# Attention on one core: k and b, v and u stacked on 64 rows, in four PSUM banks

## The chip, the cores and the metric

One core of a Trainium2 chip runs the whole program in one launch. The metric is the device time of one execution in microseconds. TensorE (PE) multiplies, VectorE (DVE), ScalarE (ACT) and GpSimd (POOL) work on SBUF, the first two of them also on PSUM, and SyncE (SP) issues the DMAs.

## The reference

Inputs r, k, v, w, a, b are 4 batches x 8 heads x 768 steps x 40, fp32. For every batch and head a 40 x 40 state runs over the steps:

```
y[t]  = r[t] @ state
Sa    = state @ a[t]
state = state * w[t] - outer(Sa, b[t]) + outer(v[t], k[t])
```

y, as 3072 tokens of 320 numbers, goes through two feed-forward stages: `(sigmoid(x @ w_gate) * (x @ w_val)) @ w_out` with 1536 inner columns, and `h = x @ w_in; (h * sigmoid(1.702 h)) @ w_out` with 2048. The change touches only the recurrence.

## The kernel before

`attention` cuts the 768 steps into 24 chunks of C = 32. Four batches of 32 steps lie on the 128 partitions; heads lie along the columns. Within a chunk the recurrence becomes small matrix products and one triangular solve of 32 x 32 for each of the 32 batch-heads; the state goes from chunk to chunk.

Every engine runs the same loop, `for c in SLOTS`, written out in full (no loop on the chip), and works in slot c on several chunks: chunk c itself (`real(c)`), the next one (`nxt`), and the chunk eight ahead (`ca = c + LEAD`), for which the triangular matrix and a turned copy of a are made early, since POOL solves four chunks' triangles at a time over four slots (`substitute`, L107 and before; semaphores `turned`, `solved`). For the first four chunks VectorE does the second half of the solve. The order on each engine is written by hand; semaphores couple the engines.

TensorE's slot, in order (line: what):
- L279, L285: p = scores of k against a, times v, plus a times state (pe_p); L293: the state turned (pe_st); L306: u = solve times p (pe_u);
- L315: k times v, and L331: b times u, summed in PSUM as the state's gain (pe_z). These are two of the four pairs that the change speaks of: the same product with (k, v) and with (b, u), 32 rows each;
- `turn_heads` (L246): k, u, r, v, a, b are transposed to have head dims on the partitions;
- `triangle` (L255): scores k.a and b.a, r.u and r.v, each 32 small matmuls;
- L371: y of the slot before turned for the store; L381: the decay of a whole chunk, picked;
- L401 and L408: y = r times state, plus scores times v (with k), plus scores times u (with b) (pe_y).

ScalarE copies the transposes out of PSUM; VectorE masks the scores (L497, L509, L512, L524), adds and decays the state (L488, L494), makes the cumulated decays of the chunk ten ahead (L503 to L519) and their reciprocal `winv` (L482), and writes y (L544). POOL scales a by `wex` and b, k by `winv` (L200, L203). SP issues the loads, per batch of 32 rows: w, a, b, k four DMAs each, r and v eight each, and two stores, in this order and each under the wait for the buffer's last reader (L118, L120, L125, L126). PSUM has eight banks, and attention uses all of them.

Of the kernel before, what the change touches and what calls it, by code (L numbers as in the profile page):

```python
def attention(nc, ctx, r, k, v, w, a, b, x_t, ahead):
    import concourse.bass as bass
# [6 lines left out]
    C = 32  # L9
# [4 lines left out]
    LEAD = 2 * G  # L14
    Z, J = 2, H // 2
# [11 lines left out]
    def sem(name):  # L27
        return ctx.enter_context(nc.semaphore(name))

    RING = dict(w=3, a=4, b=KEPT, k=KEPT, v=4, r=3)  # L30
    nat = {x: sb(f"nat_{x}", [T, n, H, D if x == "w" else HW]) for x, n in RING.items()}
    WEX, WIN, WCN = KEPT, 3, LEAD + 2
    w_turn, prod, first = (sb(n, [T, FB, C + 1]) for n in ("w_turn", "prod", "first"))
    wex = sb("wex", [T, WEX, HD])
    winc = sb("winc", [T, WIN, HD])
    winv = sb("winv", [T, 2, HD])
    wc = sb("wc", [W2, WCN, B * J])
    at = sb("at", [W2, LEAD, J * T])
    bt, kt, vt, ut = (sb(n, [W2, J * T]) for n in ("bt", "kt", "vt", "ut"))
    rt = sb("rt", [W2, 2, J * T])  # L40
    lkt = sb("lkt", [T, H, C])
    svt = sb("svt", [T, 2, H, C])
    sut = sb("sut", [T, H, C])
    state = sb("state", [W2, 2, B, J, HW])
    turned_state = sb("turned_state", [W2, B * 2, Z, D])
    p_nat = sb("p_nat", [T, HD])
    u_nat = sb("u_nat", [T, H, HW])
# [7 lines left out]
    pick = sb("pick", [T, B])  # L55
    mask, minus = sb("mask", [T, C]), sb("minus", [T, C])
    ps = ctx.enter_context(nc.psum_tensor("ps", [T, 8, 512], F32))
    BA, BB, BC, BD = 4, 5, 6, 7

    ld = {x: [sem(f"ld_{x}{i}") for i in range(3 if x in "bk" else n)] for x, n in RING.items()}  # L60
    consts, cleared, steps, late_steps = sem("consts"), sem("cleared"), sem("steps"), sem("late_steps")
    w_turned, scanned, wex_out, winc_out, winv_out = (sem(n) for n in ("w_turned", "scanned", "wex_out", "winc_out", "winv_out"))
    a_scaled, b_scaled, k_scaled = (sem(n) for n in ("a_scaled", "b_scaled", "k_scaled"))
    pe_ta, pe_tb, pe_tk, pe_tr, pe_tv, pe_tu = (sem("pe_t" + x) for x in "abkrvu")
    pe_lk, pe_lb, pe_sv, pe_su, pe_p, pe_u, pe_z, pe_st, pe_y, pe_x, pe_wc = (
        sem("pe_" + n) for n in ("lk", "lb", "sv", "su", "p", "u", "z", "st", "y", "x", "wc"))
    at_out, bt_out, kt_out, rt_out, vt_out, ut_out = (sem(f"{x}t_out") for x in "abkrvu")
    lk_out, lb_out, sv_out, su_out = (sem(n + "_out") for n in ("lk", "lb", "sv", "su"))
    p_out, u_out, st_out, y_out, x_out, wc_out = (sem(n + "_out") for n in ("p", "u", "st", "y", "x", "wc"))
    s_added, s_done = sem("s_added"), sem("s_done")  # L70
    turned, solved, xt_out = sem("turned"), sem("solved"), sem("xt_out")
    stored = [sem(f"stored{i}") for i in range(2)]

    drams = dict(w=w, a=a, b=b, k=k, v=v, r=r)
    SLOTS = range(-(LEAD + 5), NC + 2)
# [7 lines left out]

    def apart(h):
        return h % Q * 2 + h // Q
# [4 lines left out]
    def loaded(eng, x, c):  # L90
        s = ld[x]
        eng.wait_ge(s[c % len(s)], (32 if x in "rv" else 16) * B * (c // len(s) + 1))
# [17 lines left out]
    def _(sp):  # L110
        def load(x, c):
            s = ld[x]
            for i in range(B):
                dst = nat[x][i * C:(i + 1) * C, c % RING[x], :, 0:D]
                src = drams[x][i, :, c * C:(c + 1) * C].rearrange("h t d -> t h d")
                if x in "rv":
                    for y in range(Y):
                        sp.dma_start(dst[:, y::2], src[:, y * Q:(y + 1) * Q]).then_inc(s[c % len(s)], 16)  # L118
                else:
                    sp.dma_start(dst, src).then_inc(s[c % len(s)], 16)  # L120
# [6 lines left out]

        for c in SLOTS:
            n = c + LEAD + 4
            if real(n):  # L130
                upto(sp, w_turned, n - 2)
                load("w", n)
            n = c + LEAD + 3
            if real(n):
                upto(sp, pe_ta, n - 3)
                load("a", n)
                upto(sp, pe_y, n - KEPT + 1)
                upto(sp, b_scaled, n - 2)
                load("b", n)
                upto(sp, k_scaled, n - 2)  # L140
                load("k", n)
            n = c + 3
            if real(n):
                upto(sp, pe_tr, n - 2)
                load("r", n)
                upto(sp, pe_z, n - 3)
                load("v", n)
# [10 lines left out]
    def _(pool):  # L158
        g = nc.gpsimd

        for x in "abkrv":
            g.memset(nat[x][:, :, :, D:], 0.0)
        g.memset(u_nat[:, :, D:], 0.0)
        g.memset(state[:], 0.0)
        g.memset(w_turn[:, :, 0:1], 0.0)
        g.memset(first[:], 0.0).then_inc(steps, 1)
        pool.wait_ge(steps, 1)
        g.memset(first[:, :, 0:1], 1.0)
# [3 lines left out]
        g.memset(minus[:], -1.0).then_inc(steps, 1)  # L172
        pool.wait_ge(steps, 2)
# [4 lines left out]
                        pattern=[[-C, B]], channel_multiplier=1).then_inc(steps, 1)  # L178
        MADE = 3 + B
        for i in range(B):  # L180
            pool.wait_ge(steps, 3 + i)
            rows = slice(i * C, (i + 1) * C)
            g.affine_select(out=mask[rows], in_=mask[rows], compare_op=ALU.is_gt, fill=0.0, base=0,
                            pattern=[[1, C]], channel_multiplier=-1)
            g.affine_select(out=minus[rows], in_=minus[rows], compare_op=ALU.is_gt, fill=0.0, base=0,
                            pattern=[[1, C]], channel_multiplier=-1).then_inc(steps, 1)
        pool.wait_ge(steps, MADE)
        pool.sem_inc(consts, 1)
        STEPS = 1 + 2 * (C - 2)
        PER = (C - 2 + G - 1) // G  # L190

        def by_head(t):
            return t.rearrange("p (h e) -> p h e", e=D)

        def scale(x, c):
            t = nat[x][:, c % RING[x], :, 0:D]
            loaded(pool, x, c)
            if x == "a":
                pool.wait_ge(wex_out, c + 1)
                g.tensor_tensor(t, t, by_head(wex[:, c % WEX]), ALU.mult).then_inc(a_scaled, 1)  # L200
            else:
                pool.wait_ge(winv_out, c + 1)
                g.tensor_tensor(t, t, by_head(winv[:, c % 2]), ALU.mult).then_inc(b_scaled if x == "b" else k_scaled, 1)  # L203

        for c in SLOTS:
# [4 lines left out]
            if inverts:  # L210
# [6 lines left out]
                js = list(range(1, SHARED if n == 0 else C - 1))[part * PER:(part + 1) * PER]  # L217
                substitute(g, ws[:, n % 2], tmp, own, steps, js[0:PER // 2])
            if real(c + LEAD + 1):
                for x in "abk":  # L220
                    scale(x, c + LEAD + 1)
# [10 lines left out]
    def _(pe):  # L232
# [3 lines left out]
        def rows64(i):  # L236
            return slice(64 * i, 64 * i + D)

        def rows32(i):
            return slice(C * i, C * (i + 1))  # L240

        def turn_heads(t, bank, done):

            cols = flat(t)
            for i in range(J):
                ins = turn(ps[0:W2, bank, i * T:(i + 1) * T], cols[:, i * 2 * HW:i * 2 * HW + W2], ident[:])  # L246
            ins.then_inc(done, 1)

        def triangle(bank, lhs, rhs, done):

            for i in range(J):
                for q in range(B):
                    for z in range(2):
                        cols = slice(i * T + q * C, i * T + (q + 1) * C)
                        ins = mm(ps[rows32(q), bank + z, i * C:(i + 1) * C], lhs[rows64(z), cols], rhs[rows64(z), cols], start=True, stop=True)  # L255
            ins.then_inc(done, 1)
# [6 lines left out]
        for c in SLOTS:  # L263
            nxt, ca = c + 1, c + LEAD
            if real(c):
                kn, vn = nat["k"][:, c % RING["k"]], nat["v"][:, c % RING["v"]]
                bn = nat["b"][:, c % RING["b"]]
                st = state[:, c % 2]

                upto(pe, lk_out, c + 1)  # L270
                upto(pe, s_added, c)
                upto(pe, x_out, c - 1)
                upto(pe, wc_out, ca)
                for j in range(J):
                    for z in range(Z):
                        for q in range(B):
                            rows = rows32(q)
                            h = 2 * j + z
                            mm(ps[rows, z, j * HW:j * HW + D], lkt[rows, h], vn[rows, apart(h), 0:D], start=j == 0, stop=False, skip_group_check=True)  # L279

                upto(pe, s_done, c)
                for j in range(J):
                    for q in range(B):
                        for z in range(Z):
                            ins = mm(ps[rows32(q), z, j * HW:j * HW + D], at[rows64(z), c % LEAD, j * T + q * C:j * T + (q + 1) * C],  # L285
                                     st[rows64(z), q, turned_pair(j), 0:D], start=False, stop=True, skip_group_check=True)
# [3 lines left out]
                for q in range(B):  # L290
                    for i in range(2):
                        at0 = (q * 2 + i) * T
                        ins = turn(ps[0:W2, BC + at0 // 512, at0 % 512:at0 % 512 + W2],  # L293
                                   flat(st[:, q])[:, i * 2 * HW:i * 2 * HW + W2], ident[0:W2, 0:W2])
                ins.then_inc(pe_st, 1)

                upto(pe, p_out, c + 1)
                upto(pe, lb_out, ca)
                if ca >= NC:
                    upto(pe, ut_out, c)  # L300
                pe.wait_ge(xt_out, c // G + 1)
                m0 = c % G * H
# [884 lines left out]
```

## Time and profile before

| | |
|---|---|
| time, median of 3 runs | 1436.24 us (1436.24 to 1437.35) |
| profiled execution, its span | 1451.41 us, 1449.7 us |
| PE busy, matmuls | 1206.5 us (83%), 23304 |
| DVE, ACT, POOL busy | 499.1, 368.9, 385.9 us |
| instructions | 51203 |
| DMA | 60.22 MB, 191580 packets |

Attention takes the first half: the last y is written at 689.4 us, and the first feed-forward stage's first matmul starts at 700.6 us. In the page's 40 slices of the span, PE is 6 to 7 tenths busy in that half at a granted clock of 5 to 6 tenths, and 9 tenths busy at full clock after it. A row of a group gives busy time, mean duration and the idle time before; a row of a timeline gives start, duration and count, and in brackets the idle time before it with what ended it ("issue": nothing that the profile shows).

### The profile page before, as it was taken

How to read it: one execution, taken by the hardware profiler on the slowest of the kernel's cores; microseconds unless marked ns; L12 is line 12 of the kernel's file. 1: busy time of each engine (PE TensorE's matmuls, PEld its weight loads, DVE VectorE, ACT ScalarE, POOL GpSimd, SP SyncE). 2: the span in 40 equal slices, each digit the busy share in tenths (PEclk: the TensorE clock that was granted, in tenths of full speed). 3: DMA queues.
4: the chain of work that ended last, by engine and by line, in shares of the span. 5: the costliest groups of instructions: out<-in, count | busy, mean ns of one | idle time of the engine just before them, and what ended most of it. 6: DMA issues, size and time to landing. Idle time of an engine off the chain costs nothing. (4 is left out here: it accounts for less than half of the span.)

```text
span 1449.7 us, 51203 instructions
## 1 busy us (share of the span) xinstructions
PE 1206.5 (83%) x23304; PEld 1035.2 (71%) x23304; DVE 499.1 (34%) x720; ACT 368.9 (25%) x652; POOL 385.9 (27%) x522
## 2 busy tenths in 40 slices
PE   3337677777777867777799999999999999999998
PEld 2226566666666756666588888888887999999997
DVE  7543233233343121111443222222324444344343
ACT  1112122121221212111342222222223333333332
POOL 5636335344344271000467001010102301011000
PEclk9998656566566655565799999999999999999999
DMA  5543333333421111100333010100102111010000
GB/s 76 78 59 51 55 54 55 57 48 50 89 45 31 22 28 22 27 14 14 98 104 117 22 40 5 35 18 0 58 0 77 41 41 40 0 40 18 0 18 18
DMA packets 191580, 60.22 MB, mean 42 GB/s; under 512 B 162849, under 2 KB 184865, under 8 KB 191393
## 3 DMA queue, kind: packets, MB, share of 16 engines
q1 hardware_dynamic: 191392, 57.34, 19.4%
q8 instruction: 164, 2.69, 0.8%
q14 instruction: 24, 0.19, 0.0%
HBM read 45.48 MB, written 11.80 MB: 40 GB/s over the span
## 5 line engine op out<-in xcount | busy, mean ns | idle before, releaser
L579 POOL CAST x_a<-x_in 128x1536 f32 (+1 forms) x12 | 18.0, 1502 | 534.6 <-PE ps_s L1040 158.3
L898 DVE TENSOR_TENSOR h<-sig,ps_m 128x512 f32<-128x512 f32 x72 | 49.5, 687 | 214.3 <-PE ps_m L803 214.3
L1021 PE MATMUL ps_s<-wo_hi,g_lo 128*128 128x320 f32 x384 | 118.7, 309 | 0.0
L1020 PE MATMUL ps_s<-wo_lo,g_hi 128*128 128x320 f32 x384 | 118.5, 309 | 0.0
L1019 PE MATMUL ps_s<-wo_hi,g_hi 128*128 128x320 f32 x384 | 118.2, 308 | 0.0
L1105 DVE TENSOR_TENSOR g<-sig,ps_s 128x512 f32<-128x512 f32 x96 | 65.9, 687 | 134.1 <-ACT sig L1083 134.1
L107 POOL TENSOR_TENSOR ws<-ws,tmp 128x58 f32<-128x58 f32 (+10 forms) x167 | 97.0, 581 | 13.1
L1093 DVE TENSOR_TENSOR g_lo<-g,g_hi 128x512 fp32r<-128x512 f32 x96 | 74.6, 777 | 65.9 <-ACT g_hi L1067 65.9
L1083 ACT ACTIVATE sig<-ps_s 128x512 f32<-128x512 f32 x96 | 57.5, 599 | 147.7 <-PE ps_s L1040 147.7
L488 DVE TENSOR_TENSOR state<-state,ps 104x320 f32<-104x320 f32 x48 | 21.2, 483 | 195.2 <-PE ps L331 195.2
L104 POOL TENSOR_TENSOR tmp<-ws 128x58 f32<-128x58 f32 (+10 forms) x167 | 85.2, 510 | 11.8
L879 DVE TENSOR_TENSOR h_lo<-h,h_hi 128x512 fp32r<-128x512 f32 x72 | 64.2, 892 | 53.3 <-ACT h_hi L834 53.3
L859 ACT ACTIVATE sig<-ps_m 128x512 f32<-128x512 f32 x72 | 43.1, 598 | 151.7 <-PE ps_m L803 151.7
L420 ACT COPY p_nat<-ps 128x320 f32<-128x320 f32 x24 | 10.2, 425 | 280.3 <-PE ps L285 280.3
L1036 PE MATMUL ps_s<-x_a,wi_hi 128*128 (+1 forms) x192 | 75.7, 394 | 3.2 <-PEq L1161 3.2
L1067 ACT CAST g_hi<-g 128x512 fp32r<-128x512 f32 x96 | 59.6, 620 | 68.8 <-DVE g L1105 68.0
L1037 PE MATMUL ps_s<-x_l,wi_hi 128*128 (+1 forms) x192 | 75.8, 395 | 0.0
L1019 PEld LDWEIGHTS ps_s<-wo_hi,g_hi 128*128 128x128 f32 x384 | 72.1, 188 | 3.7
L1020 PEld LDWEIGHTS ps_s<-wo_lo,g_hi 128*128 128x128 f32 x384 | 72.1, 188 | 3.7
L1038 PE MATMUL ps_s<-x_a,wi_lo 128*128 (+1 forms) x192 | 74.7, 389 | 0.0
L834 ACT CAST h_hi<-h 128x512 fp32r<-128x512 f32 x72 | 44.6, 620 | 111.9 <-DVE h L898 111.9
L1021 PEld LDWEIGHTS ps_s<-wo_hi,g_lo 128*128 128x128 f32 x384 | 72.1, 188 | 0.0
(154 smaller groups left out, 2734.9 us busy)
## 6 DMA issues: line engine op xcount, KB each, us to landing
x_in<-x_t SPq DMA_DIRECT2D x12, 512.0 KB, 4.1
stage<-moe_w_out_dram SPq DMA_DIRECT2D x14, 320.0 KB, 3.2
nat_w<-w_dram SPq DMA_DIRECT2D x96, 40.0 KB, 2.2
nat_a<-a_dram SPq DMA_DIRECT2D x96, 40.0 KB, 2.3
nat_b<-b_dram SPq DMA_DIRECT2D x96, 40.0 KB, 2.2
nat_k<-k_dram SPq DMA_DIRECT2D x96, 40.0 KB, 2.3
nat_r<-r_dram SPq DMA_DIRECT2D x192, 20.0 KB, 2.0
nat_v<-v_dram SPq DMA_DIRECT2D x192, 20.0 KB, 1.9
```

Source lines behind the costliest of these rows:

```text
L104: engine.tensor_tensor(tmp[:, 0:below, 0:j], ws[:, j + 1:C, j:j + 1].to_broadcast([T, below, j]), ws[:, j:j + 1, 0:j].to_broadcast([T, bel ...
L107: engine.tensor_tensor(ws[:, j + 1:C, 0:j], ws[:, j + 1:C, 0:j], tmp[:, 0:below, 0:j], ALU.add).then_inc(step, 1)
L879: vec.tensor_tensor(h_lo[:, f % 2], h[:, f % 2], h_hi[:, f % 2].bitcast(F32), ALU.subtract).then_inc(s["lo_done"], 1)
L1019: mm(acc, g_hi[:, f % HB, rows], wo_hi[:, f], start=(f == 0), stop=False)
L1020: mm(acc, g_hi[:, f % HB, rows], wo_lo[:, f], start=False, stop=False)
L1021: ins = mm(acc, g_lo[:, f % HB, rows], wo_hi[:, f], start=False, stop=(f == NF - 1))
L1036: mm(h, wi_hi[:, k, cols], xa[k], start=(k == 0), stop=False)
L1037: mm(h, wi_hi[:, k, cols], xl[k], start=False, stop=False)
L1038: mm(h, wi_lo[:, k, cols], xa[k], start=False, stop=False)
L1067: nc.scalar.copy(g_hi[:, f % HB], g[:, f % 2]).then_inc(s["hi_done"], 1)
L1093: nc.vector.tensor_tensor(g_lo[:, f % HB], g[:, f % 2], g_hi[:, f % HB].bitcast(F32), ALU.subtract).then_inc(s["lo_done"], 1)
L1105: nc.vector.tensor_tensor(g[:, f % 2], sig[:, f % 2], ps[:, f % HB], ALU.mult).then_inc(s["g_done"], 1)
```

## The change

`attention` alone is rewritten. k and b of a batch share one tile, `nat_kb`: 64 rows hold k's 32 steps and b's 32 steps of one batch, two such halves lie on the 128 partitions, and `BP = 2` pairs of batches lie along the columns. `k_rows(i)` and `b_rows(i)` name the 32 rows of batch i; for batches 2 and 3 k and b change places. v and u share `wide_vu` likewise. Each pair of groups (scores against a; state's gain; scores against r; scores times v and u) becomes one group of 64-row tiles. The scores against a, masked, are kept in `lkt` for eight chunks; ScalarE copies b's part with a minus sign into the solve's input `lc`. `winv` is spread to the rows of k and b by eight more DMAs per chunk; the scaled pair is widened to 64 columns a head by ScalarE (`wide_kb`), as a last step of the slot before. SP's loads of r and v come two and one slots later than before. Attention uses PSUM banks 0 to 3 (X0, X1, Y0, Y1), and each is written and read several times in a slot.

```diff
+    BP = B // 2
+    nat_kb = sb("nat_kb", [T, KEPT, BP, HD])
+    wide_kb = sb("wide_kb", [T, BP, H, HW])
+    nat_v = sb("nat_v", [T, 3, BP, H, D])
+    wide_vu = sb("wide_vu", [T, BP, H, HW])
+    X0, X1, Y0, Y1 = 0, 1, 2, 3
+    def k_rows(i):
+        return quarter(i % 2 * 2 + i // 2)
+    def b_rows(i):
+        return quarter(i % 2 * 2 + 1 - i // 2)
...
     # SP, after w and a
+                upto(sp, kb_scaled, n - 2)
+                for i in range(B):
+                    sp.dma_start(by_head(nat_kb[k_rows(i), n % KEPT, i // 2]), steps_of(k, i, n)).then_inc(ld_kb[n % 3], 16)
+                    sp.dma_start(by_head(nat_kb[b_rows(i), n % KEPT, i // 2]), steps_of(b, i, n)).then_inc(ld_kb[n % 3], 16)
...
     # SP, after r and v
+            n = c + LEAD + 1
+            if real(n):
+                sp.wait_ge(winv_out, n + 1)
+                upto(sp, kb_scaled, n)
+                for i in range(B):
+                    for rows in (k_rows(i), b_rows(i)):
+                        sp.dma_start(winv_kb[rows, i // 2], winv[quarter(i), n % 2]).then_inc(spread, 16)
...
     # POOL
+        def scale_kb(c):
+            t = flat(nat_kb[:, c % KEPT])
+            loaded(pool, ld_kb, 2 * B, c)
+            pool.wait_ge(spread, 16 * 2 * B * (c + 1))
+            g.tensor_tensor(t, t, flat(winv_kb[:]), ALU.mult).then_inc(kb_scaled, 1)
...
     # TensorE: p, state turned, u, a turned, kb turned, then
+                pe.wait_ge(vu_out, c + 1)
+                upto(pe, at_out, ca + 1)
                 for j in range(J):
+                    for i in range(BP):
+                        for o in range(2):
+                            for z in range(Z):
+                                h, col = 2 * j + z, (i * J + turned_pair(j)) * HW
+                                ins = mm(ps[part(z), X0 + o, col:col + D], head(kb[half(o), i], h), wide_vu[half(o), i, apart(h), 0:D], start=True, stop=True)
+                ins.then_inc(pe_z, 1)
...
     # then kb.a scores, vu and r turned, y turned, decay, r.vu scores, y
...
     # ScalarE, the last step of slot c
+            n = ca + 1
+            if real(n):
+                act.wait_ge(kb_scaled, n + 1)
+                upto(act, pe_kbt, n)
+                copy(wide_kb[:, :, :, 0:D], nat_kb[:, n % KEPT].rearrange("p i (h e) -> p i h e", e=D)).then_inc(kb_wide, 1)
...
     # VectorE
+                dve.wait_ge(pe_u, c + 1)
+                loaded(dve, ld_v, 2 * B, c)
+                for i in range(BP):
+                    ins = vec.scalar_tensor_tensor(wide_vu[:, i, :, 0:D], ps[:, X0].rearrange("p (h e) -> p h e", e=HW)[:, :, 0:D], take_u[:, i:i + 1],
+                                                   nat_v[:, c % 3, i], ALU.mult, ALU.add)
+                ins.then_inc(vu_out, 1)
```

## Rows read from the trace of the kernel before

**Rows 1.** Busy time by stretch: stretch, length, busy us (instructions) by engine, clock, DMA.
```profile
core 0: us, PE busy (x) PEld busy (x) DVE busy (x) ACT busy (x) POOL busy (x), PEclk, DMA share, GB/s
300.00:400.00 100.00, 72.93 (x3112) 62.74 (x3113) 32.98 (x50) 19.27 (x40) 43.02 (x73) 0.60 0.35 64
```

**Rows 2.** TensorE's timeline from 333 to 338 us: start, us, line, operation, count.
```profile
333.97 1.08 PE L408 MATMUL ps<-nat_k,svt 32*32 32x40 f32 x52 [1.85 <-issue]
334.80 0.26 PE L408 MATMUL ps<-nat_b,sut 32*32 32x40 f32 x1
334.86 0.27 PE L408 MATMUL ps<-nat_k,svt 32*32 32x40 f32 x2
334.86 1.26 PE L408 MATMUL ps<-nat_b,sut 32*32 32x40 f32 x61
335.89 0.24 PE L279 MATMUL ps<-nat_v,lkt 32*32 32x40 f32 x1
335.92 0.27 PE L408 MATMUL ps<-nat_b,sut 32*32 32x40 f32 x2
335.93 0.39 PE L279 MATMUL ps<-nat_v,lkt 32*32 32x40 f32 x8
337.75 1.15 PE L279 MATMUL ps<-nat_v,lkt 32*32 32x40 f32 x55 [1.43 <-issue]
```

**Rows 3.** DMA queue of instructions (packets, MB, share): 100:690, 560:640, 5:75 us.
```profile
q8 instruction: 147, 2.41, 1.8%
...
q8 instruction: 21, 0.34, 1.9%
...
q8 instruction: 5, 0.08, 0.5%
```

**Rows 4.** Groups by line and shape, TensorE.
```profile
L408 PE MATMUL ps<-nat_b,sut 32*32 32x40 f32 x1536 | 35.5, 263 | 17.0 <-issue 17.0
L315 PE MATMUL ps<-nat_v,nat_k 32*40 32x40 f32 x1536 | 25.8, 266 | 4.3 <-issue 4.3
```

**Rows 5.** VectorE's timeline, y of chunks 0, 15 and 23.
```profile
129.34 0.49 DVE L544 TENSOR_TENSOR y_nat<-ps,wex 128x320 f32<-128x320 f32 x1 [6.00 <-PE ps L408]
...
518.11 0.49 DVE L544 TENSOR_TENSOR y_nat<-ps,wex 128x320 f32<-128x320 f32 x1 [4.60 <-PE ps L408]
...
689.36 0.49 DVE L544 TENSOR_TENSOR y_nat<-ps,wex 128x320 f32<-128x320 f32 x1 [5.01 <-PE ps L408]
```

**Rows 6.** SP queue's timeline in the lead-in.
```profile
18.54 1.93 SPq L120 DMA_DIRECT2D nat_w<-w_dram  x4
```

**Rows 7.** SP queue's timeline: a slot's first DMAs, the next slot's, a pause.
```profile
189.47 2.68 SPq L120 DMA_DIRECT2D nat_w<-w_dram  x4
...
212.31 3.21 SPq L120 DMA_DIRECT2D nat_w<-w_dram  x4
...
330.42 3.24 SPq L120 DMA_DIRECT2D nat_a<-a_dram  x4
336.23 1.79 SPq L120 DMA_DIRECT2D nat_b<-b_dram  x4
```

**Rows 8.** TensorE's timeline from 590 us.
```profile
590.24 1.29 PE L306 MATMUL ps<-p_nat,xt 32*32 32x40 f32 x64
591.46 0.97 PE L315 MATMUL ps<-nat_v,nat_k 32*40 32x40 f32 x64
```

**Rows 9.** DMA issues of the whole span: count, KB each, us to landing.
```profile
nat_k<-k_dram SPq DMA_DIRECT2D x96, 40.0 KB, 2.3
```

**Rows 10.** Groups by line and shape, the other engines.
```profile
L203 POOL TENSOR_TENSOR nat_k<-nat_k,winv 128x320 f32<-128x320 f32 x24 | 21.7, 905 | 4.9 <-DMA nat_k<-k_dram 4.9
L488 DVE TENSOR_TENSOR state<-state,ps 104x320 f32<-104x320 f32 x48 | 21.2, 483 | 195.2 <-PE ps L331 195.2
L437 ACT COPY vt<-ps 104x512 f32<-104x512 f32 x24 | 14.1, 589 | 7.4 <-PE ps L246 7.4
```

**Rows 11.** VectorE's timeline: its share of the first solve, first and last.
```profile
96.59 0.36 DVE L104 TENSOR_TENSOR xt<-ws 128x234 f32<-128x234 f32 x1
...
106.58 1.25 DVE L539 STREAM_TRANSPOSE xt<-ws 128x1024 f32<-128x1024 f32 x1
```

More of the change, by code:

```diff
@@ L64, in attention @@
[L64 to L69, printed above, removed]
+    a_scaled, kb_scaled, kb_wide = (sem(n) for n in ("a_scaled", "kb_scaled", "kb_wide"))
@@ L70, in attention @@
+    pe_at, pe_kbt, pe_rt, pe_vut, pe_lkb, pe_svu, pe_p, pe_u, pe_z, pe_st, pe_y, pe_x, pe_wc = (
+        sem("pe_" + n) for n in ("at", "kbt", "rt", "vut", "lkb", "svu", "p", "u", "z", "st", "y", "x", "wc"))
+    at_out, kbt_out, rt_out, vut_out, lkb_out, svu_out, p_out, vu_out, st_out, y_out, x_out, wc_out = (
+        sem(n + "_out") for n in ("at", "kbt", "rt", "vut", "lkb", "svu", "p", "vu", "st", "y", "x", "wc"))
+    pe_rs = sem("pe_rs")
     s_added, s_done = sem("s_added"), sem("s_done")
-    turned, solved, xt_out = sem("turned"), sem("solved"), sem("xt_out")
+    lc_out, turned, solved, xt_out = sem("lc_out"), sem("turned"), sem("solved"), sem("xt_out")
@@ L110, in _, with steps_of, by_head @@
     def _(sp):
[L111 to L120, printed above, removed]
+        def steps_of(x, i, c):
+            return x[i, :, c * C:(c + 1) * C].rearrange("h t d -> t h d")
+        def by_head(t):
+            return t.rearrange("p (h d) -> p h d", d=D)
         def store(c):
@@ L159, in _ @@
         g = nc.gpsimd
[L161 to L168, printed above, removed]
         g.memset(ident[:], 0.0)
@@ L274, in _ @@
                 for j in range(J):
                     for z in range(Z):
[L276 to L279, printed above, removed]
+                        for i in range(B):
+                            mm(ps[b_rows(i), X0 + z, j * HW:j * HW + D], lk[k_rows(i), z, i // 2 * J + j], vn[k_rows(i), i // 2, apart(2 * j + z)],
+                               start=j == 0, stop=False, skip_group_check=True)
@@ L287, in _ @@
                 ins.then_inc(pe_p, 1)
                 upto(pe, y_out, c)
[L290 to L294, printed above, removed]
+                if c == 0:
+                    upto(pe, wc_out, ca)
+                    upto(pe, lkb_out, ca)
@@ L295, in _ @@
+                for i in range(2 * B):
+                    ins = turn(ps[0:W2, Y0 + i // 4, i % 4 * T:i % 4 * T + W2], flat(state[:, i // 2])[:, i % 2 * 2 * HW:i % 2 * 2 * HW + W2], ident[0:W2, 0:W2])
                 ins.then_inc(pe_st, 1)
[L297 to L300, printed above, removed]
+                pe.wait_ge(p_out, c + 1)
                 pe.wait_ge(xt_out, c // G + 1)
-                m0 = c % G * H
@@ L303, in _ @@
                 for h in range(H):
-                    for q in range(B):
-                        rows = rows32(q)
-                        ins = mm(ps[rows, BA, apart(h) * HW:apart(h) * HW + D], xt[rows, c // G % 2, :, m0 + h], head(p_nat[rows], h), start=True, stop=True)
+                    for i in range(B):
+                        ins = mm(ps[b_rows(i), X0, apart(h) * HW:apart(h) * HW + D], xt[b_rows(i), c // G % 2, :, c % G * H + h], head(p_nat[b_rows(i)], h),
+                                 start=True, stop=True)
@@ new lines, in _ @@
+            if real(ca):
+                pe.wait_ge(kbt_out, ca + 1)
+                pe.wait_ge(at_out, ca + 1)
+                for j in range(J):
+                    for i in range(BP):
+                        for o in range(2):
+                            for z in range(Z):
+                                col, b0 = (i * J + j) * C, j * T + (2 * i + o) * C
+                                ins = mm(ps[half(o), Y0 + z, col:col + C], kbt[part(z), i, j * T + 64 * o:j * T + 64 * o + 64], at[part(z), ca % LEAD, b0:b0 + C],
+                                         start=True, stop=True)
+                ins.then_inc(pe_lkb, 1)
@@ new lines, in _ @@
+            if real(c):
+                pe.wait_ge(s_added, c + 1)
+                for i in range(BP):
+                    ins = turn_heads(wide_vu[:, i], X0 + i)
+                ins.then_inc(pe_vut, 1)
+                loaded(pe, ld_r, 2 * B, c)
+                upto(pe, lkb_out, ca + 1)
+                pe.wait_ge(st_out, c + 1)
+                turn_heads(nat_r[:, c % 2], Y0).then_inc(pe_rt, 1)
+            if real(c - 1):
+                pe.wait_ge(y_out, c)
+                upto(pe, lkb_out, ca + 1)
+                upto(pe, st_out, c + 1)
@@ new lines, in _ @@
+                    for i in range(BP):
+                        for o in range(2):
+                            for y in range(Y):
+                                col, b0 = (i * Q + q) * C, q * T + (2 * i + o) * C
+                                ins = mm(ps[half(o), X0 + y, col:col + C], vut[part(y), i, q * T + 64 * o:q * T + 64 * o + 64], rt[part(y), b0:b0 + C],
+                                         start=True, stop=True)
+                ins.then_inc(pe_svu, 1)
+                upto(pe, x_out, c)
@@ new lines, in _ @@
+                upto(pe, wc_out, ca + 1)
+                for y in range(Y):
+                    for q in range(Q):
+                        for i in range(B):
+                            ins = mm(ps[quarter(i), Y0 + y, q * HW:q * HW + D], rt[part(y), q * T + i * C:q * T + (i + 1) * C],
+                                     turned_state[part(y), (i % 2 * 2 + i // 2) * 2 + q // 2, q % 2], start=q == 0, stop=False, skip_group_check=True)
+                ins.then_inc(pe_rs, 1)
+                pe.wait_ge(svu_out, c + 1)
@@ L410, in _ @@
+                pe.wait_ge(pe_rs, c + 1)
+                for y in range(Y):
+                    for q in range(Q):
+                        for i in range(B):
+                            rows = half(i % 2)
+                            ins = mm(ps[quarter(i), Y0 + y, q * HW:q * HW + D], svu[rows, y, i // 2 * Q + q], head(kb[rows, i // 2], y * Q + q),
+                                     start=False, stop=True, skip_group_check=True)
                 ins.then_inc(pe_y, 1)
@@ new lines, in _ @@
+                dve.wait_ge(pe_z, c + 1)
+                upto(dve, s_done, c)
+                now = state[:].rearrange("p i j e -> p (i j) e")[:, :, 0:D]
+                vec.tensor_tensor(now, now, ps[0:W2, X0:X0 + 2].rearrange("p o (m e) -> p (o m) e", e=HW)[:, :, 0:D], ALU.add).then_inc(s_added, 1)
+            if real(ca):
+                dve.wait_ge(pe_lkb, ca + 1)
+                upto(dve, lc_out, ca - LEAD + 1)
+                vec.tensor_tensor(lkt[:, ca % LEAD], scores(Y0), masks, ALU.mult).then_inc(lkb_out, 1)
@@ L498, in _ @@
             n = ca + 2
             if real(n):
-                loaded(dve, "w", n)
+                loaded(dve, ld_w, B, n)
                 upto(dve, scanned, n)
-                vec.transpose(w_turn[:, :, 1:], blocks(nat["w"][:, n % 3].rearrange("p h e -> p (h e)"))).then_inc(w_turned, 1)
+                vec.transpose(w_turn[:, :, 1:], blocks(nat_w[:, n % 3])).then_inc(w_turned, 1)
                 dve.wait_ge(w_turned, n + 1)
```

369 lines of the change are left out of this document (152 added, 217 removed).

## The prediction

> **What bounds the kernel now.** I read the busy time by stretch first. In the middle of attention TensorE is busy for 72.93 of 100 us at a granted clock of 0.60 of 2.4 GHz, between its two levels [rows 1]; 27 us of 100 are idle, so the question is what ends the idle time. TensorE's timeline answers it: the reader sees idle times of 1.4 to 1.9 us that end by "issue" (no semaphore, no DMA), and the matmuls between two of them, 52 + 1 + 2 + 61 + 1 + 2 + 8, make 127 [rows 2]. Then the DMA view: a queue named "instruction" moves blocks of 16 KB, 147 of them from 100 to 690 us (one per 4.01 us) and 21 from 560 to 640 us (one per 3.81 us) [rows 3]. A matmul here is two instructions (a weight load and a matmul), so 127 of them are one block if an instruction has 64 bytes. I read this as: TensorE runs a straight program faster than its code arrives, and its pace is one block of 127 pairs per 4 us.
>
> The count confirms it. A loop of 32 matmuls in the source leaves 64 pairs (1536 in 24 slots [rows 4]); a transpose leaves one. A slot has twelve such groups (768), 24 head transposes, 8 of the state, 3 of y and 16 for the decay: 819 pairs, 6.45 blocks, 25.9 us at 4.01. y_nat comes every (518.1 - 129.3) / 15 = 25.9 us [rows 5]. From slot 16 the look-ahead work (4 for a, 4 for b, 64 for their scores, 16 for the decay) is gone: 731 pairs, 5.76 blocks, 21.9 us at 3.81, against (689.4 - 518.1) / 8 = 21.4 us. So executing pairs is not what costs, fetching them is.
>
> The view of SP's queue shows the next limit. In the lead-in four loads take 1.93 us, 0.4825 each, back to back [rows 6]. In a loaded slot 34 DMAs run from 189.47 to 212.31 without a pause, 0.672 each [rows 7]: 16.4 us of issue and 6.4 us more, 1.0 us for each of the 6.4 code blocks that arrive meanwhile. Around 334 us SP pauses for 2.57 us only [rows 7]. Issuing loads is the second bound, close under the first.
>
> **The change, part by part.** *Matmuls.* b with k and u with v on 64 rows merge eight groups into four: 256 pairs go per slot. 64 x 8 + 4 (a) + 8 (kb) + 8 (vu) + 4 (r) + 8 (state) + 3 + 16 = 563 pairs, 4.43 blocks: 17.8 us per slot by fetch, and 471 pairs, 3.71 blocks, 14.1 us in the last eight. No row shows a 64 x 64 tile. Bounds for 64 pairs: 0.97 us (the L315 group, 32 rows by 40 columns) and 1.29 us (the L306 group, 32 by 32 [rows 8]); I take 1.0, by the wider tile, and either is hidden under the fetch; a group of 64 rows could also be quicker than both, which the fetch would swallow.
>
> *SP's queue.* It loses nothing: w, a, k, b are 4 DMAs each, r and v 8 each, the stores 2. It gains 8 per slot, the spreading of winv to the rows of k and b: 42 instead of 34. No row shows a DMA from SBUF to SBUF; I bound its issue by 0.43 (a store) and 0.672, and take 0.4825, the nearest many rows. A full slot of SP is then 42 x 0.4825 + 4.43 x 1.0 = 24.7 us, more than TensorE's 17.8: SP's queue becomes the bound as long as it loads look-ahead data. SP waits for pe_y, vu_out, pe_rt and w_turned, all of the slot before; with TensorE waiting for SP these are some 10 us old, so they cost nothing; that cover is gone if TensorE needs over 24 us.
>
> *The new wait.* Slot c's spread lands (2.3 us, as a load [rows 9]), POOL scales 640 columns (two of 0.905 [rows 10]), ScalarE widens them (about 0.75, by L437's 0.589 for 512 columns): 4.9 us after SP ends slot c. This widening is ScalarE's last instruction of slot c, and p_nat of slot c + 1 is queued behind it, and TensorE's u group behind that. So TensorE does the p and state groups, then stands until SP's end + 4.9 us, then needs 0.4 us for p_nat and 427 pairs (3.36 blocks, 13.5 us) to y: y(c+1) = SP's end of slot c + 18.8 us. Add the p and state groups of the next slot (about 4 us): 22.8, just under 24.7. Every fourth slot VectorE's y_nat also waits behind POOL's solve, which now ends after the spread; some 5 us, taken back within the slot by that slack.
>
> *Lead-in.* By the loop bounds 276 DMAs come before SP's slot 0 (196 up to the same place before): 0.8 + 276 x 0.4825 = 134 us, and about 10 fetches (736 pairs of TensorE's own are 6; other engines as in the row of 5 to 75 us [rows 3]) make 144. POOL's first solve is now after the spread, so VectorE's share (96.59 to 106.58, and 1.25 for the turn [rows 11]) follows at 148: u of slot 0 at 159, y(0) at 172 against 129.3. This is the loss.
>
> *Four banks.* With no look-ahead work to fill them, the last slots show waits: for vu (two operations like L488's 0.483 [rows 10]), for the state's addition (as much), for vut (1024 columns, two of 0.589, less the 1.4 us of r and x turns): 2.3 us. If they fall wholly under fetches a slot is 14.1 us, if not at all 16.4; I take 16, because a block's stall and a wait seldom coincide.
>
> *Other edits* cost nothing while SP or fetch is late: VectorE's masks get twice as wide but four become two; ScalarE adds four small copies to lc and the widening (some 3 us) and loses two copies; POOL scales the same columns; the memsets move from POOL to VectorE.
>
> **The sum.** SP from slot 0 to 14: 2 x 40 + 10 x 42 + 38 + 2 x 26 = 590 DMAs, 284.7 us, and 15 x 4.43 fetches, 66.5 us: SP ends slot 14 at 495.2. y(15) = 514.0 (518.1 before). Eight slots of 16: y(23) = 642.0, against 689.4: 47.4 us less. What follows is untouched. The profiled execution (1451.4 us) would be 1404; it lies 15.2 us above the median shown, 1436.24, and I take the difference from that: 1389 us.
>
> The Trainium skill ("Runtime: NRT & Kernel Launch", section "Instruction fetch mechanics") says that code is fetched in 16 KiB blocks and that this is mostly hidden, since dispatch is slower than the fill. The block size agrees with [rows 3]; "hidden" does not agree with idle times at each 127th pair [rows 2], though no row shows the cause by name. If the rule held the change would be worth the execution of its pairs alone, rival 2.
>
> **Rivals.** *1. SP is not held by fetches* (fewer of them, fewer collisions): 590 x 0.4825 = 284.7, y(23) = 144 + 284.7 + 18.8 + 128 = 575.5, 114 less: 1322. For it: the lead-in's even 1.93 us. Against: 0.672 in every loaded slot. 10%.
>
> *2. The idle time is not code fetch:* only the execution of 256 pairs goes, about 4 x 0.95 = 3.8 us per slot, so slots are 22 us of TensorE where SP allows, 18 at the end, and slots 13 and 14 (16.9 by SP) 5 longer: 8 x 2 + 2 x 5 = 26 more than the sum, 1415. Against: counts agree twice with the pace. 10%.
>
> *3. SP's queue costs more than the merge saves* (the other side). Place: SP, slots 0 to 14. It decides from 590 x = 689.4 - 128 - 18.8 - 144, x = 0.676 us per DMA; 0.672 is what a loaded slot shows now. If the excess goes with DMAs and not with fetches, the change is a draw; at 0.70 (SBUF as source adding its part) it is 14 us slower: 1450. For it: the row itself. Against: the excess is absent where few blocks arrive [rows 3, 6]. 15% slower, 4% a draw.
>
> *4. The merge doesn't merge:* a 64-row fp32 matmul left four pairs instead of two. Then slots stay 25.9 and 21.4 and the lead-in's 43 us are lost: 1479. Against: 40-row and 32-row groups both leave two. 2%.
>
> **How the numbers follow.** Forecast 59%: 1389, its own range 1360 to 1416 (0.55 to 0.64 per DMA). Faster is forecast and rivals 1 and 2, 79%; a draw 4%; slower 17%. A difference under 0.2% (3 us) could not be told from none. The range takes in rival 1 and stops short of the draw: 1320 to 1432.
>
> **What would show it.** Right: some 563 pairs a slot; SP back to back until about 495 us at 0.58 to 0.60 per DMA; TensorE idle before the u group on p_nat, that on the widening, that on POOL, that on the spread; y(0) near 172, y(15) near 514, then 16 us apart. Wrong: SP pausing in slots 2 to 12 (TensorE or a chain is the bound); more than 0.676 per DMA; idle time that stays without blocks of 127; last slots over 18 us.

## The result and the profile after

The change made the kernel slower: 1455.32 us, median of 4 runs (1453.2 to 1465.36), beside 1436.80 us for the kernel before on the same chip. The ratio is 1.014, 95% interval 1.0098 to 1.0181. The profiled execution took 1465.36 us (span 1463.6), and every number of the trace below is of that one.

TensorE has less to do, as forecast. The page of after, then busy time by stretch and the queue of instructions of the whole span:

```profile
PE 1139.3 (78%) x17160; PEld 984.4 (67%) x17160; DVE 510.1 (35%) x703; ACT 425.5 (29%) x700; POOL 376.7 (26%) x489
...
q8 instruction: 116, 1.90, 0.6%
```
```profile
300.00:400.00 100.00, 55.06 (x2140) 48.36 (x2141) 34.63 (x47) 27.84 (x47) 39.71 (x66) 0.69 0.34 60
```

23304 matmuls became 17160, and 24 slots x 256 is 6144, all of the difference. The whole span fetched 116 blocks of code instead of 164: the 48 that are gone are 6144 pairs at 128 a block. In the stretch of [rows 1] TensorE is now busy for 55 us of 100 where it was busy for 73. Its idle time by "issue" fell from 27.0 to 14.1 us there, and 31.0 us of waits for other engines came in. When y of chunks 0, 15 and 23 is written stands in VectorE's timeline (to be read beside [rows 5]); what TensorE waits for, and what is waited for behind it, in the waits of 200 to 500 us (us in total, times, longest):

```profile
182.87 0.49 DVE L561 TENSOR_TENSOR y_nat<-ps,wex 128x320 f32<-128x320 f32 x1 [2.86 <-PE ps L415]
...
555.86 0.45 DVE L561 TENSOR_TENSOR y_nat<-ps,wex 128x320 f32<-128x320 f32 x1
...
699.45 0.49 DVE L561 TENSOR_TENSOR y_nat<-ps,wex 128x320 f32<-128x320 f32 x1 [1.82 <-PE ps L415]
```
```profile
POOL nat_kb L227 <- DMA winv_kb<-winv: 180.0, 12, 20.5
...
ACT wide_kb L465 <- POOL nat_kb L227: 137.3, 11, 19.5
...
PE ps L317 <- ACT p_nat L428: 46.2, 8, 8.9
...
PE ps L310 <- DVE y_nat L561: 36.7, 3, 16.9
```

y(0) comes 53.5 us later than before, y(15) 37.7 later, y(23) 10.1 later. From y(23) to the first feed-forward matmul it is 11.25 us (11.24 before). The two feed-forward stages, which the change does not touch, take 753.0 us here, 749.1 before and 751.0 in the first experiment's run below; that difference is between executions. So the whole question lies in attention: the slots do get shorter, but they do not win back what the lead-in loses.

In the slots it is SP that POOL waits for. SP's timeline of one loaded slot and the start of the next, and then all of SP's waits from 150 to 535 us:

```profile
251.98 5.68 SPq L177 DMA_DIRECT2D winv_kb<-winv  x8
257.70 0.58 SPq L137 DMA_DIRECT2D x_t<-x_turn  x1
258.32 0.50 SPq L138 DMA_DIRECT2D x_t<-x_turn  x1
258.87 2.22 SPq L145 DMA_DIRECT2D nat_w<-w_dram  x4
...
277.86 6.27 SPq L177 DMA_DIRECT2D winv_kb<-winv  x8
```
```profile
SPq L161 <- PE ps L272: 1.8, 1, 1.8
SPq L154 <- PE ps L415: 1.4, 1, 1.4
SPq L177 <- DVE winv L498: 0.3, 1, 0.3
SPq L169 <- DVE wide_vu L506: 0.2, 1, 0.2
SPq L137 <- ACT x_turn L447: 0.2, 1, 0.2
```

SP waits for 3.9 us in 385: it issues almost without a pause. The chain that hangs on it is seen from one end of the spread (277.86 + 6.27 = 284.13) on, in the timelines of POOL, ScalarE and TensorE:

```profile
285.54 1.53 POOL L227 TENSOR_TENSOR nat_kb<-nat_kb,winv_kb 128x640 f32<-128x640 f32 x1 [19.38 <-DMA winv_kb<-winv]
287.10 0.73 ACT L465 COPY wide_kb<-nat_kb 128x640 f32<-128x640 f32 x1 [9.99 <-POOL nat_kb L227]
287.73 0.42 ACT L428 COPY p_nat<-ps 128x320 f32<-128x320 f32 x1
288.20 1.29 PE L317 MATMUL ps<-p_nat,xt 32*32 32x40 f32 x64 [4.19 <-ACT p_nat L428]
```

Scaling, widening, p_nat and the u group follow each other within 0.1 us, and TensorE has stood for 4.19 us.

### The profile page after: what moved, and what is told of

Same layout as the page of the kernel before. It is cut to its first block and busy times, and to the rows that moved or that the text cites. A ratio compares the mean times of both kernels' runs of the same rounds, so it can differ in the third digit from the quotient of the medians.

```text
span 1463.6 us, 39162 instructions
## 1 busy us (share of the span) xinstructions
PE 1139.3 (78%) x17160; PEld 984.4 (67%) x17160; DVE 510.1 (35%) x703; ACT 425.5 (29%) x700; POOL 376.7 (26%) x489
## 3 DMA queue, kind: packets, MB, share of 16 engines
q1 hardware_dynamic: 200608, 65.22, 20.6%
## 5 line engine op out<-in xcount | busy, mean ns | idle before, releaser
L227 POOL TENSOR_TENSOR nat_kb<-nat_kb,winv_kb 128x640 f32<-128x640 f32 x24 | 36.8, 1532 | 307.9 <-DMA winv_kb<-winv 288.4
L272 PE MATMUL ps<-ident,wide_kb 128*104 128x128 f32 x192 | 42.6, 397 | 72.2 <-ACT wide_kb L465 72.2
L317 PE MATMUL ps<-p_nat,xt 32*32 32x40 f32 x1536 | 32.0, 263 | 72.5 <-ACT p_nat L428 49.6
L272 PEld LDWEIGHTS ps<-ident,wide_kb 128*104 128x104 f32 x192 | 36.7, 198 | 76.0 <-ACT wide_kb L465 75.5
L317 PEld LDWEIGHTS ps<-p_nat,xt 32*32 32x32 f32 x1536 | 27.8, 159 | 79.9 <-ACT p_nat L428 52.7
L506 DVE SCALAR_TENSOR_TENSOR wide_vu<-ps,take_u,nat_v 128x320 f32<-128x320 f32 x48 | 24.1, 545 | 152.3 <-PE ps L317 152.3
```

The costliest lines, as they stand in the source:

```text
L317: ins = mm(ps[b_rows(i), X0, apart(h) * HW:apart(h) * HW + D], xt[b_rows(i), c // G % 2, :, c % G * H + h], head(p_nat[b_rows(i)], h), sta ...
```

## The experiments

S is the theory that SP's queue of DMAs sets a slot's length; T that TensorE's code or the new chain of waits does. Ratios are to the kernel before on the same chip.

**The spread taken off SP** (after, with VectorE copying `winv` to the rows; everything else of the change stays).

```diff
...
-                for i in range(B):
-                    for rows in (k_rows(i), b_rows(i)):
-                        sp.dma_start(winv_kb[rows, i // 2], winv[quarter(i), n % 2]).then_inc(spread, 16)
...
+                for i in range(B):
+                    for rows in (k_rows(i), b_rows(i)):
+                        ins = vec.tensor_copy(winv_kb[rows, i // 2], winv[quarter(i), n % 2])
+                ins.then_inc(spread, 1)
...
```

> The changed kernel with the eight spreading DMAs of a slot replaced by eight VectorE copies of 32 x 320. Theory S (SP's queue sets the pace of the lead-in and of slots 0 to 14): SP goes from 42 to 34 DMAs a slot, 34 x 0.4825 + 4.4 fetches x 1.0 = 20.8 us instead of 26.3, and from 276 to 204 before slot 0; y(0) near 139 instead of 182.9, y(15) near 430 instead of 555.9, last y near 574, time about 1330 us. Rival T (the slot's chain through TensorE, ScalarE and POOL is the bound and SP only looks full): slots stay near 25 us, only the lead-in gains, about 1415 us.

Measured: 1334.14 us, ratio 0.9235 (0.9203 to 0.9268). Eight transfers a slot are the difference between a loss of 1.4% and a gain of 7.7%. y(0) is at 127.6 us (139 forecast), y(15) at 428.5 (430 forecast), and the slots take 20.1 us on the mean instead of 24.9. VectorE's timeline shows the copies, 3.31 us for the eight of this slot (2.63 to 5.49 over all slots), and behind it stands the busy time of a loaded stretch:

```profile
305.13 0.49 DVE L559 TENSOR_TENSOR y_nat<-ps,wex 128x320 f32<-128x320 f32 x1 [2.49 <-PE ps L407]
305.54 2.14 DVE L490 RECIPROCAL winv<-winc 128x320 f32<-128x320 f32 x1
307.71 3.31 DVE L495 COPY winv_kb<-winv 32x320 f32<-32x320 f32 x8
```
```profile
200.00:300.00 100.00, 79.52 (x2756) 69.64 (x2755) 61.02 (x102) 39.02 (x63) 53.35 (x87) 0.68 0.35 57
```

**The widening moved** (after, with ScalarE's `wide_kb` copy behind p_nat and turned_state of the next slot, so p_nat no longer queues behind it).

```diff
+                act.wait_ge(kb_scaled, ca + 1)
+                upto(act, pe_kbt, ca)
+                copy(wide_kb[:, :, :, 0:D], nat_kb[:, ca % KEPT].rearrange("p i (h e) -> p i h e", e=D)).then_inc(kb_wide, 1)
...
-                act.wait_ge(kb_scaled, n + 1)
...
```

> The changed kernel with ScalarE's widening of k and b moved from the end of slot c behind the copies of p and of the turned state in slot c + 1, so that p_nat no longer queues behind the spread. Theory S: SP stays at 26.3 us a slot, only the way from SP's last spread to y(15) gets shorter by some 4 us; about 1450 us. Rival T: u, which now waits for p_nat behind the widening (4 to 9 us a slot), starts early, and slots 0 to 15 lose 4 us each; about 1390 us.

Measured: 1456.17 us, ratio 1.0079 (1.0056 to 1.0103), close to S. As S had it, y(15) comes sooner after SP's end of slot 14, 20.6 us instead of 25.9, and the rest stays: SP waits for 2.0 us from 150 to 535 us. The new chain of waits is where SP's lateness becomes visible, not what causes it: without its first link a slot still has SP's length.

**The spread twice** (after, with eight more such transfers a slot to a tile that nothing reads).

```diff
+                for i in range(B):
+                    for rows in (k_rows(i), b_rows(i)):
+                        sp.dma_start(winv_dd[rows, i // 2], winv[quarter(i), n % 2]).then_inc(again, 16)
...
```

> The changed kernel with eight more DMAs a slot, the spread copied a second time to a tile that nobody reads. Theory S: 24 x 8 DMAs at 0.62 us on SP's queue are 119 us, all of them on the path; about 1574 us. Rival T: SP has slack, they are hidden for the most part; under 1480 us.

Measured: 1571.79 us, ratio 1.0868 (1.0832 to 1.0903). That is 115.6 us more than the experiment before it, which ran on the same chip, or 0.60 us for each of 192 transfers; after itself did not run there, and by the ratios (1.0868 against 1.014) it is 0.55. In the traces SP ends slot 14 at 649.8 us instead of 529.9, 0.62 us for each. In SP's timeline the second eight cost what the first do:

```profile
313.45 4.97 SPq L182 DMA_DIRECT2D winv_kb<-winv  x8
318.46 5.02 SPq L186 DMA_DIRECT2D winv_dd<-winv  x8
```

**Before, with narrow matmuls** (8 of the 12 groups of 64 cut to 8 moving columns; 32 of 40 columns of their results are left out).

```diff
+    N = 8
...
-                            mm(ps[rows, z, j * HW:j * HW + D], lkt[rows, h], vn[rows, apart(h), 0:D], start=j == 0, stop=False, skip_group_check=True)
+                            mm(ps[rows, z, j * HW:j * HW + N], lkt[rows, h], vn[rows, apart(h), 0:N], start=j == 0, stop=False, skip_group_check=True)
...
```

> The kernel before with eight of its twelve 64-pair groups a slot cut from 40 to 8 moving columns: the same instructions, a fifth of the streaming. It leaves out 32 of 40 columns of p, u, the state's gain and y. Fetch theory (a block of 127 pairs per 4 us): nothing changes, 1430 to 1440 us. Rival E (execution of the pairs sets the pace): some 0.3 us per group, 8 x 0.3 x 24 = 58 us less, about 1380 us.

Measured: 1446.28 us, ratio 1.0007 (0.9987 to 1.0027): nothing. It is a weaker test than I had meant, because 64 narrow pairs are hardly quicker than 64 wide ones (TensorE's timeline: L316 here is L315 of [rows 8], 0.86 against 0.97 us):

```profile
335.96 0.86 PE L316 MATMUL ps<-nat_v,nat_k 32*40 32x8 f32 x64
338.52 1.01 PE L247 MATMUL ps<-ident,nat_k 128*104 128x128 f32 x4 [1.70 <-issue]
```

It speaks against the columns as the price, and the idle times by "issue" are still there. It does not quite exclude them: from 150 to 500 us the granted clock was 0.61 here and 0.63 in the kernel before, so part of what the columns gave may have gone there.

**w issued by ScalarE** (the first experiment's kernel, SP left with 30 DMAs a slot).

```diff
-                    sp.dma_start(by_head(nat_w[quarter(i), n % 3]), steps_of(w, i, n)).then_inc(ld_w[n % 3], 16)
...
+            n = ca + 4
+            if real(n):
+                upto(act, w_turned, n - 2)
...
```

> The kernel with the spread by VectorE (1334 us), and the four loads of w per slot issued by ScalarE at the end of its slot instead of by SP. Theory S (SP is still the bound there: 490 DMAs take 285 of 310 us): SP has 30 DMAs a slot, 48 fewer before slot 0; the lead-in gains some 20 us and the slots 1 to 1.5 us each until TensorE's 18 us: about 1296 us. Rival A (ScalarE's copies stand behind the issues, 0.5 us each): what SP gains is lost between the widening and p_nat, 1320 to 1340 us.

Measured: 1335.05 us, ratio 0.931 (0.9292 to 0.9327): no gain. The time is rival A's, its cause is not: TensorE waits for ScalarE for 8.3 us from 150 to 400 us, less than the 11.6 without this edit. The lead-in does not gain 20 us: y(0) comes at 130.1, 2.5 us later, and SP waits there for POOL's scaling of k and b (20.8 us before 107 us). With the spread gone, SP is not the only bound any more. In the first experiment's kernel it waits for 3.0 us from 107 to 410 us; here it pauses, as its waits in the same stretch show, and the slots keep their 20 us. The last line is the busy time of this kernel from 150 to 400 us; TensorE stands by "issue" for 46.3 us of it and waits for another engine for 9.5:

```profile
SPq L149 <- PE ps L402: 18.9, 6, 9.8
SPq L156 <- PE ps L259: 5.6, 1, 5.6
```
```profile
150.00:400.00 250.00, 193.06 (x7106) 168.82 (x7106) 155.79 (x261) 98.53 (x161) 133.61 (x225) 0.72 0.36 63
```

**vu's transposes in banks of their own** (the first experiment's kernel, PSUM banks 4 and 5 for the transposes that wait for the state's addition).

```diff
-    X0, X1, Y0, Y1 = 0, 1, 2, 3
+    X0, X1, Y0, Y1, V0 = 0, 1, 2, 3, 4
...
-                pe.wait_ge(s_added, c + 1)
+                upto(pe, vut_out, c)
                 for i in range(B):
-                    ins = turn_heads(wide_vu[:, i], X0 + i)
+                    ins = turn_heads(wide_vu[:, i], V0 + i)
```

> The kernel with the spread by VectorE (1334 us), with the transposes of vu written to two further banks (4 and 5), so that they no longer wait for VectorE's addition to the state in X0 and X1 (0.94 us a slot in the last eight). Theory B (four banks cost this wait): the last eight slots lose 0.9 us each and the others, bound by SP, nothing: about 1327 us. Rival F (a code block is late in that place anyway): no change, 1334 us.

Measured: 1330.38 us, ratio 0.9275 (0.9255 to 0.9295). The last eight slots take 134.4 us instead of 140.3, 0.74 us a slot, while the wait was 0.94 us; in the seven traces that have the change with its four banks and all columns they take 140.3 to 146.4. The time of the whole lies too near the first experiment's (measured on another chip) to be told apart. Both edits in one kernel:

> The spread by VectorE, the loads of w by ScalarE and the two further banks together. Theory S with B: both gains add, and the banks now count in the slots 0 to 15 too, since SP no longer binds there: about 1280 us. Rivals A and F: 1320 us or more.

Measured: 1329.4 us, ratio 0.9252 (0.9228 to 0.9275), not 1280: the two do not add up to more. The last eight slots take 133.4 us, and the slots before them still 20.1 us each.

**Narrow matmuls again** (the first experiment's kernel, six groups cut to 8 columns; 32 of 40 columns are left out).

```diff
+    N = 8
...
-                                     state[part(z), i % 2 * 2 + i // 2, turned_pair(j), 0:D], start=False, stop=True, skip_group_check=True)
+                                     state[part(z), i % 2 * 2 + i // 2, turned_pair(j), 0:N], start=False, stop=True, skip_group_check=True)
...
```

> The kernel with the spread by VectorE (1334 us), with the five groups of 40 moving columns cut to 8 (p, its state part, u, the state's gain, both y groups: six groups of 64 pairs). It leaves out 32 of 40 columns of these. Theory M (with 471 pairs a slot the last eight slots are execution and waits more than code fetch): about 0.3 us per group, 1.8 us per slot, so 14 us less in the last eight and nothing where SP binds: about 1320 us. Rival F (fetch binds as it did before the change): 1334 us.

Measured: 1341.2 us, ratio 0.9345 (0.9328 to 0.9362), not faster. Busy time from 150 to 400 us, first of the wide kernel, then of the narrow one; the granted clock, third from the end, is lower in the narrow one, and TensorE is busy for longer, so this run does not tell what the columns cost at an equal clock:

```profile
150.00:400.00 250.00, 194.17 (x6998) 169.91 (x6995) 150.95 (x256) 99.17 (x160) 130.51 (x218) 0.71 0.35 61
```
```profile
150.00:400.00 250.00, 204.18 (x6892) 184.70 (x6891) 153.13 (x252) 96.75 (x157) 127.99 (x215) 0.58 0.35 61
```

**The spread in the loads' shape** (after, `winv_kb` padded to 64 columns a head, so that each transfer has rows of 160 bytes by head), with after itself as a control.

```diff
-    winv_kb = sb("winv_kb", [T, BP, HD])
+    winv_kb = sb("winv_kb", [T, BP, H, HW])
...
+                        sp.dma_start(winv_kb[rows, i // 2, :, 0:D], by_head(winv[quarter(i), n % 2])).then_inc(spread, 16)
...
```

> The changed kernel with the spread tile padded to 64 columns a head (40 used), so that the eight spread transfers a slot have rows of 160 bytes by head at both ends, as the loads have, with the same bytes. Theory S (SyncE's queue sets the slot and the price of a spread transfer follows its row shape): 192 transfers at about 0.45 us instead of 0.62 us, 1.4 us a slot, y(23) some 20 to 27 us earlier, time about 1430 us. Theory M (the price follows the source, which lies in the on-chip memory, whatever the row): unchanged, about 1455 us, like the control.

> The changed kernel again, as the control of the run beside it on the same chip: about 1455 us, ratio to the kernel before about 1.013, by both theories.

Measured: 1463.87 us, ratio 1.0176 (1.0133 to 1.0219); the control 1457.12 us, ratio 1.0133 (1.009 to 1.0177). The second half of this theory S fails: the shape of the rows does not make the transfer cheaper. SP's issues by tile (ns: least, median, most), padded, then the control's spread and one of its loads:

```profile
L177 SPq DMA_DIRECT2D winv_kb<-winv x192: 591/611/1863, 26.4 to 531.1; - x192
```
```profile
L177 SPq DMA_DIRECT2D winv_kb<-winv x192: 512/591/2015, 26.4 to 525.4; - x192
...
L154 SPq DMA_DIRECT2D nat_kb<-k_dram x96: 311/451/1937, 6.7 to 476.2; - x96
```

What else differs is the source in SBUF. It is not enough by itself: the stores of y read SBUF too and take 0.477 us at the median in the kernel before. Why a transfer from SBUF to SBUF takes 0.591 stays open; no run took that alone.

## Why the prediction was wrong

For the lead-in and slots 0 to 14 the mechanism stands, and its price does not; for the last eight slots the mechanism itself was in part wrong. The forecast was y(23) at 642.0 us, the trace has 699.4: 57.4 us. By the forecast's own terms: the end of SP's lead-in +9.9, SP's slots 0 to 14 +24.8, from there to y(15) +7.1, the last eight slots +15.6. The profiled execution would by this be 1404 + 57.4 = 1461.4, and is 1465.36; the feed-forward stages are the other 3.9. The median lies 10.0 us under the profiled execution and not 15.2, so the median missed by 66 us. The control, whose profiled execution took 1455.23 us, has the same four terms at +9.5, +21.4, +5.2 and +12.9.

**The step that failed: "I bound its issue by 0.43 (a store) and 0.672, and take 0.4825, the nearest many rows."** The spread's median issue is 0.591 us, and the next DMA follows some 0.03 us later: 4.94 to 5.06 us for eight where nothing interferes, 0.62 each. That is 0.14 us more than I took, 27 us over 192 transfers: 10 of them in the 72 of the lead-in, its whole excess, and 17 of the 24.8 in slots 0 to 14. It lies within my two bounds; what failed is the choice near the lower one. Rows of loads were the nearest rows by engine, but the transfer was of a kind that no row showed. Even so it alone does not make the change a loss: at 0.672, my upper bound, for the spread alone the sum would have been 36 us later, 1425. Four misses of one sign do it, and this is the largest; without it the time would be, as an estimate, 1455 - 27 = 1428, a gain. No single sign of being wrong that the prediction named came true: SP hardly paused, its price stayed under 0.676, the stalls kept their blocks, and the last slots took 17.9 us on the mean. It was the signs of being right that failed: y(0) at 182.9 instead of 172, y(15) at 555.9 instead of 514, 0.637 us per DMA instead of 0.58 to 0.60.

**A transfer left out.** Nine DMAs for the feed-forward stage stand between SP's loads in slot 10 (442.88 to 448.21 us). They are in the kernel before too; my 590 has none of them. They cost 5.4 us, most of what is left of the 24.8.

**Right: SP is the bound.** SP issues back to back, 0.637 us per counted DMA over slots 0 to 14 (376.0 / 590). Spread moved away: -8.9% against after (0.9235 / 1.014); doubled: 0.60 us each in full. The part for fetches was right in size and in cause: 58 blocks came from 154 to 497 us, one per 5.9 us, so 4.5 in a slot of 26.4 us (4.43 forecast). In the same stretch 56 of SP's issues took over 0.9 us, and by the times of the packets in the trace each of them began within 0.6 us of the start of a block. They took 1.46 us on the mean, some 1.0 us more than their neighbours, which is what the prediction had set per block.

**Right: the chain behind the spread.** From SP's end of slot c to y(c + 1) it is 16.1 to 21.7 us in slots 1 to 12 without every fourth, 18.8 on the mean (18.8 forecast). Every fourth slot is 39 to 49 us long instead of the 5 us more I named: POOL ends its solve after the spread, VectorE turns the result and has y_nat queued behind that, and TensorE, which needs the PSUM bank of y for the next state, waits for y_nat:

```profile
478.44 1.25 DVE L556 STREAM_TRANSPOSE xt<-ws 128x1024 f32<-128x1024 f32 x1 [19.57 <-POOLq L255]
479.61 0.46 DVE L561 TENSOR_TENSOR y_nat<-ps,wex 128x320 f32<-128x320 f32 x1
480.12 1.63 PE L310 MATMUL ps<-ident,state 104*104 104x104 f32 x8 [16.86 <-DVE y_nat L561]
```

It is taken back, as forecast: the slot after such a one takes 13.5 to 16.3 us, and SP, which sets the mean, waits for 3.9 us in all. Only at the end does this fail. SP leaves slots 13 and 14 after 16.4 and 16.3 us while TensorE needs 21.1 and 20.0 for its own, so y(15) comes 25.9 us after SP's end; the sum had let SP rule there too. That is the 7.1.

**Wrong by 1.9 us a slot: the last eight slots,** 17.9 us each (16 forecast). TensorE's timeline of one of them:

```profile
593.38 0.61 PE L294 MATMUL ps<-nat_v,lkt 32*32 32x40 f32 x19 [1.60 <-issue]
593.92 0.94 PE L301 MATMUL ps<-state,at 40*32 40x40 f32 x64
594.79 1.63 PE L310 MATMUL ps<-ident,state 104*104 104x104 f32 x8
596.35 1.29 PE L317 MATMUL ps<-p_nat,xt 32*32 32x40 f32 x64
598.77 1.30 PE L345 MATMUL ps<-wide_vu,nat_kb 64*40 64x40 f32 x64 [1.13 <-DVE wide_vu L506]
601.02 1.95 PE L272 MATMUL ps<-ident,wide_vu 128*104 128x128 f32 x8 [0.94 <-DVE state L513]
602.76 1.06 PE L272 MATMUL ps<-ident,nat_r 128*104 128x128 f32 x4
603.61 0.67 PE L377 MATMUL ps<-ident,y_nat 128*128 128x128 f32 x3
604.64 1.14 PE L397 MATMUL ps<-rt,vut 40*64 40x32 f32 x64 [0.37 <-ACT rt L441]
605.71 0.79 PE L406 MATMUL ps<-turned_state,rt 40*32 40x40 f32 x64
606.65 0.37 PE L415 MATMUL ps<-nat_kb,svu 64*32 64x40 f32 x18
608.34 1.02 PE L415 MATMUL ps<-nat_kb,svu 64*32 64x40 f32 x46 [1.31 <-issue]
```

The three waits that I had named make 2.4 us (2.3 forecast), and a 64-row group takes 1.0 to 1.3 us, within its bounds. Between the two stalls by "issue" lie 380 matmuls, 3 x 127 less one: of three blocks only one still stops TensorE, two arrive under the waits. What I got wrong is the rest. From 557 to 699 us TensorE is busy for 106.5 us, 13.3 a slot, stalls by "issue" for 16.1 us, 2.0 a slot, and waits 2.3. I had set a slot to the fetches' 14.1 and let waits add to it; but the execution alone is nearly as long as the fetches, and what waits it has and stalls that are left both come on top. In the last eight slots of before (518 to 690 us) it was 16.0 busy, 5.2 by "issue" in 32 stalls, and 0.3 of waits: three quarters of a slot were execution, so "executing pairs is not what costs, fetching them is" was not so, and the block per 4 us was no fixed pace (29 blocks in these 142 us of after, one per 4.9). The merge gained 2.7 and 3.2 us and gave 2.0 back in waits. Not all of that is the four banks, as I had it: the wait for wide_vu (1.13 in the slot shown) comes with u stacked on v, since the state's gain can't start before u is there; the wait for the state (0.94) is the banks', as the experiment with banks of their own shows.

**The rivals.** *3* happened in its place, SP's slots 0 to 14, and nearly as it was put: it was to decide at 0.676 us per DMA with my other terms; with those measured, (689.4 - 143.6 - 25.9 - 153.9) / 590 = 0.620, and 0.637 is over it. 1450 was forecast for it, 1455 came. That its number came so near is luck: it had 0.70 per DMA, and the other terms' misses filled the gap. *1* fell: each block still costs SP about 1.0 us. That the spread taken off SP gives 1334, near its 1322, says nothing for it. *2*, that the stalls are not code, has its number for the last slots right (18, measured 17.9) and its cause wrong. No experiment changed the code's size alone, but the trace of before ties the stalls to it: by the times of the packets, each of TensorE's 57 idle times of over 0.4 us by "issue" from 150 to 500 us ends 1.2 to 1.6 us after a block of code has landed, while blocks are 4 us apart. The stalls also went from 32 to 15 in eight slots with fewer pairs, they stayed when columns went, and their distance in pairs is still a multiple of 127, give or take a few. The Trainium skill ("Runtime: NRT & Kernel Launch", section "Instruction fetch mechanics") holds the fetch to be mostly hidden. With 5.2 us of a 21.4 us slot, the trace of before does not agree. *4* fell by the count of matmuls.

What holds the slots of the first experiment's kernel at 20 us is, by the traces, two full engines. SP has 3.0 us of waits in 303 there. TensorE has 250 us from 150 to 400 us filled with 194.2 of execution, 40.6 by "issue" and 14.1 of waits for others; with SP relieved of w it is 193.1, 46.3 and 9.5, so 96% of the stretch is its own execution and code, and relieving SP gains nothing. Open: what would shorten TensorE's part. Fewer columns did not, but they came with the clock at 0.58 instead of 0.71.

## What to carry to other kernels

An edit that moves work from a busy engine to a queue must be priced on that queue, and by a row of the same kind of transfer: an issue of 0.59 instead of 0.45 us, 192 times on a queue that hardly pauses, is some 27 us of time. Where a bound is crossed, ask which small part crosses it: here eight transfers a slot, replaced by eight copies on VectorE (2.6 to 5.5 us), turned 1.4% slower into 7.7% faster (1334 us, better than both kernels). And where stalls, waits and execution are all close to a slot's length, add them up by what each shows alone; the largest of them is only a lower bound.

## What the runs showed of the hardware

- A transfer from SBUF to SBUF of 32 rows x 1280 bytes (40 KB) took SP 0.591 us to issue at the median, a load from HBM of the same 40 KB 0.451; rows of 160 bytes made it 0.611. It landed in 1.9 us, no slower than the loads (2.1).
- Merging two groups of 64 fp32 matmuls into one of 64-row tiles made that one, at the median of the groups that no stall cut, 1.05 us long for the state's gain (0.97 for each of the two before), 1.02 for the last part of y (1.29 each) and 1.14 for the scores (0.76 each). With 8 columns instead of 40 a group of 32 rows took 0.86 instead of 0.97 us. Five times fewer columns left the kernel's time unchanged at best, and in the merged kernel the granted clock of the stretch was 0.58 instead of 0.71 of 2.4 GHz, both between the two levels (1.2 and 2.4 GHz).
- A block of code of 16 KB made the issue of a DMA on SP that met it about 1.0 us longer (56 issues, 58 blocks from 154 to 497 us of after), and TensorE's idle times of over 0.4 us by "issue" ended 1.2 to 1.6 us after a block had landed (57 of 57 from 150 to 500 us of before).
- Eight copies of 32 x 320 on VectorE took 2.6 to 5.5 us, against 4.9 to 7.3 us of SP's time for the eight transfers.
